# Moving the addition of 1e-9 to the softmax sums from VectorE to GpSimd, between the steps of its rotation, with new orders on all engines

## The diff under test

Three things are done.

1. The addition leaves `invert` on DVE. POOL does it as `add_tiny`, a TENSOR_TENSOR of `sums` and a new tile `tiny` (128 x 5, filled with 1e-9 by a memset at the start), between the two multiplications of a rotation and its combining steps. There it waits for E4 of the head in question (`expd`). DVE's reciprocal waits for `sum_plus` as before, which POOL now counts.
2. `scale_x` in turn `it` now takes heads `2*it-4` and `2*it-3`, one turn later than before, and stands behind the weights' high part. On SP the `sums_back` of the even head moves from the start of the turn behind V, weights, q and k.
3. The order strings of PE, ACT and DVE change.

```diff
-    ORDER = steps("T0 S0 T1 P0 S1 T2 V0 T3 V1 S2 T4 V2 T5 P1 S3 T6 V3 T7 S4 V4 V5 V6 V7")
-    ACT_ORDER = steps("H0 H1 v0 P0 P1 E0 H2 P2 H3 E1 H4 O0 H5 P3 E2 H6 H7 E3 O1 E4")
-    DVE_ORDER = steps("M0 I0 L1 M1 P0 L2 P1 P2 M2 L4 O0 L5 M3 P3 L6 L7 M4 O1")
+    ORDER = steps("S0 T0 T1 P0 S1 T2 V0 S2 T3 V1 V2 T4 T5 P1 S3 V3 T6 T7 V4 V5 S4 V6 V7")
+    ACT_ORDER = steps("H0 H1 E0 P0 H2 P1 P2 E1 H3 v0 O0 H4 H5 P3 E2 H6 H7 E3 O1 E4")
+    DVE_ORDER = steps("M0 I0 L1 M1 L2 P0 P1 P2 M2 O0 L4 L5 M3 P3 L6 L7 M4 O1")
...
             def slots(it, w=None, first=0, tiles=1, more=True, start=False):
                 if not start:
-                    sums_back(it, -2)
                     next_v(it, 0)
                 if w is not None:
                     load_w1(w, it, first, tiles)
                 if more:
                     next_qk(it, 0)
                 if not start:
+                    sums_back(it, -2)
                     sums_out(it, -1)
                     sums_back(it, -1)
...
+            def add_tiny(it, i, kk):
+
+                if isinstance(it, int) and it * 2 + kk < 0:
+                    return
+                pool.wait_ge(expd, upto(it, kk, NT, NT))
+                g.tensor_tensor(inverted[:, i, D:D + NT], sums[:, i, :], tiny[:, :], ALU.add).then_inc(sum_plus, 1)
...
                 g.tensor_tensor(times_sin[:, :, :, :], raw_qk[i][:, :, :, :], both(sin), ALU.mult).then_inc(rope_step, 1)
+                if not first:
+
+                    add_tiny(it, 1 - i, kk - 3)
                 pool.wait_ge(rope_step, upto(it, kk - 1, 2, 2))
...
                 rotate(it, 0, 2, False)
                 split_w1_hi(it, n)
+                if scaling:
+                    scale_x(it - 2)
                 split_v(it, 0, 0)
                 pool.wait_ge(w_hi, it + 1)
                 rotate(it, 1, 3, False)
                 split_w1_lo(it)
-                if scaling:
-                    scale_x(it - 1)
                 split_v(it, 1, 1)
...
             def invert(it, i, kk):
 
-                dve.wait_ge(expd, upto(it, kk, NT, NT))
                 me = inverted[:, i, D:D + NT]
-                d_.tensor_scalar(me, sums[:, i, :], 1e-9, None, ALU.add).then_inc(sum_plus, 1)
                 dve.wait_ge(sum_plus, upto(it, kk, 1, 1))
                 d_.reciprocal(me, me).then_inc(sum_inv, 1)
```

More of the change, by code:

```diff
@@ L171, in attention_rwkv_mixer @@
         sums = r("sums", [P, 2, NT])
+        tiny = r("tiny", [P, NT])
         inverted = r("inverted", [P, 2, P])
@@ L527, in slots @@
                 split_w1_lo(it)
-                if scaling:
-                    scale_x(it - 1)
                 split_v(it, 1, 1)
             slots(0, 1, False)
-            with pool.Fori(1, N_WV) as it:
+            slots(1, 1, False)
+            with pool.Fori(2, N_WV) as it:
                 slots(it, it, True)
@@ L537, in _, with piece_of_wv @@
             last = HEADS // 2 - 1
-            split_v(last, 0, 0)
-            for n in range(last, HALF_UNITS):
+            def piece_of_wv(n):
                 split_w1_hi(n, N_WV)
@@ L542, in _ @@
                 split_w1_lo(n)
[L543 to L547, removed]
+            add_tiny(last, 1, -1)
+            scale_x(last - 2)
+            split_v(last, 0, 0)
+            piece_of_wv(last)
+            add_tiny(last, 0, 0)
+            scale_x(last - 1)
+            split_v(last, 1, 1)
+            piece_of_wv(last + 1)
+            add_tiny(last, 1, 1)
+            for n in range(last + 2, HALF_UNITS):
+                piece_of_wv(n)
+                if n == last + 3:
+                    scale_x(last)
             for n, (size, sources, hi, lo, _) in enumerate(TOK_UNITS):
@@ L1141, in _ @@
             d_.memset(sums[:, :, :], 1.0)
+            d_.memset(tiny[:, :], 1e-9)
             d_.memset(inverted[:, :, :], 0.0)
```

## The computation

```python
q_rot, k_rot = rotate(q), rotate(k)          # x1*cos - x2*sin, x1*sin + x2*cos
scores = q_rot @ k_rot.T / sqrt(D)
scores = scores - max(scores)
attn = exp(scores)
attn = attn / (sum(attn) + 1e-09)            # the 1e-09 of this change
attn_out = attn @ v
x = attn_out, heads side by side             # then a gated layer and a token and channel mixer
```

## Baseline

| what | value |
|---|---|
| median of 3 runs | 1021.89 us (1019.54 to 1022.29) |
| the profiled execution, its own time | 1021.8 us |
| its span | 1020.0 us |
| PE busy (matmul) | 982.3 us, 96% |
| PE weight loads | 923.4 us, 91% |
| DVE busy | 618.0 us, 61% |
| ACT busy | 533.5 us, 52% |
| POOL busy | 298.2 us, 29% |
| chain that ended last | PE 84%, DVE 5%, ACT 5%, issue 4% |

### One profiled run, no edit

The page is one execution under the profiler, slowest core; times in us unless marked ns, Lnnn a source line. Parts: engine busy times, 40 slices in busy tenths (PEclk is TensorE's granted clock), DMA queues, the critical chain, the costliest instruction groups (busy, mean ns, idle before and its releaser), DMA issues.

```text
span 1020.0 us, 21144 instructions
## 1 busy us (share of the span) xinstructions
PE 982.3 (96%) x7008; PEld 923.4 (91%) x7008; DVE 618.0 (61%) x1202; ACT 533.5 (52%) x1280; POOL 298.2 (29%) x291
## 2 busy tenths in 40 slices
PE   4999999999999989999999999999999999999997
PEld 4888888888888889999999998879999999999997
DVE  5998998999899879876678663553122221221220
ACT  3999999999999964444444443542112121131120
POOL 6777777678777322000000001350000000000000
PEclk9999999999999999999999999999999999999999
DMA  4223223222221010000000001310000000000000
GB/s 104 64 75 84 77 73 102 75 74 60 54 60 48 26 61 2 1 0 0 0 0 0 0 0 62 124 62 1 17 8 24 1 23 23 0 23 23 0 23 23
DMA packets 72958, 37.71 MB, mean 37 GB/s; under 512 B 63168, under 2 KB 64224, under 8 KB 72928
## 3 DMA queue, kind: packets, MB, share of 16 engines
q1 hardware_dynamic: 72640, 37.00, 13.1%
q10 hardware_dynamic: 288, 0.33, 0.1%
HBM read 32.51 MB, written 4.80 MB: 37 GB/s over the span
## 4 chain that ended last, share of the span: by engine, by line
PE 84%; DVE 5%; ACT 5%; issue 4%; DVEq 0%; DMA 0%; ACTq 0%; SPq 0%
PE psum L645 20%; PE psum L647 19%; PE psum L646 19%; PE psum L613 7%; PE psum L595 6%; PE psum L633 5%; PE psum L627 4%; DVE inverted L1090 1%; ACT o_lo L867 1%; ACT probs L847 1%; PE psum L584 1%; PE psum L733 1%; PE psum L809 1%; DVE pT_lo L1084 1%; PE psum L579 1%
## 5 line engine op out<-in xcount | busy, mean ns | idle before, releaser
L1016 ACT ACTIVATE h_hi<-psum 128x288 fp32r<-128x288 f32 x96 | 39.4, 410 | 245.9 <-PE psum L647 245.9
L613 PE MATMUL psum<-ident,probs 128*128 128x128 f32 x800 | 134.7, 280 | 9.9 <-DVE pT_lo L1084 6.8
L1067 DVE TENSOR_REDUCE neg_max<-psum 128x1 f32<-128x576 f32 (+1 forms) x160 | 120.0, 750 | 12.9 <-PE psum L595 11.0
L613 PEld LDWEIGHTS psum<-ident,probs 128*128 128x128 f32 x800 | 95.0, 142 | 35.0 <-DVE pT_lo L1084 15.6
L1259 DVE SCALAR_TENSOR_TENSOR h_lo<-psum,h_hi 128x288 fp32r<-128x288 f32 x96 | 43.9, 457 | 125.9 <-ACT h_hi L1016 125.9
L847 ACT ACTIVATE probs<-psum,neg_max 128x576 f32<-128x576 f32 (+1 forms) x160 | 118.2, 738 | 3.8 <-DVE neg_max L1067 1.4
L645 PE MATMUL psum<-u_hi,wc_hi 128*128 128x288 f32 x384 | 114.4, 298 | 0.2 <-DVEq L1253 0.2
L645 PE MATMUL psum<-h_hi,wc_hi 128*128 128x288 f32 x384 | 113.7, 296 | 0.0
L646 PE MATMUL psum<-u_lo,wc_hi 128*128 128x288 f32 x384 | 113.4, 295 | 0.0
L646 PE MATMUL psum<-h_lo,wc_hi 128*128 128x288 f32 x384 | 113.4, 295 | 0.0
L647 PE MATMUL psum<-u_hi,wc_lo 128*128 128x288 f32 x384 | 113.0, 294 | 0.0
(11 more groups left out here) (131 smaller groups left out, 2792.3 us busy)
## 6 DMA issues: line engine op xcount, KB each, us to landing
stage_w<-in_moe_w_ch_dram SPq DMA_DIRECT2D x8, 768.0 KB, 4.4
rb<-sum_rows SPq DMA_DIRECT2D x32, 144.0 KB, 2.9
out_dram<-stage_out SPq DMA_DIRECT2D x8, 576.0 KB, 3.7
raw_qk<-in_q_dram SPq DMA_DIRECT2D x32, 128.0 KB, 2.3
raw_qk<-in_k_dram SPq DMA_DIRECT2D x32, 128.0 KB, 2.3
raw_v<-in_v_dram SPq DMA_DIRECT2D x32, 128.0 KB, 2.2
w_raw<-in_moe_w_k_dram SPq DMA_DIRECT2D x4, 512.0 KB, 3.6
w_raw<-in_moe_w_v_dram SPq DMA_DIRECT2D x4, 512.0 KB, 3.5
```

The costliest lines, as they stand in the source:

```text
L613: ins = t.transpose(bank[:, at:at + P], probs[i][:, tile, at_key:at_key + P], ident[:, :])
L1016: a.activation(h2_hi[:, f, :], psum[:, f % 4, 0:HALF], ACT.Relu).then_inc(h2_hi_ready, 1)
L1067: d_.tensor_reduce(neg_max[0:m, at:at + 1], score_banks[at][0:m, :, 0:HALF], AX.XY, ALU.max, negate=True).then_inc(maxed, 1)
```

## A guess before measuring

Bound taken: each slot's chain of ACT from O1 to H5, DVE's L5 to L7, then PE. Slots save 6.4 us, start 0.3, last slot 0.1: 6.8 us off 1021.8, forecast 1015.0 us, range 1009 to 1019.

## On the chip

New time over old: 0.9967, so close to no change.

The changed kernel took 1017.74 us (median of 7 runs, 1016.53 to 1019.7); beside it the kernel before took 1021.19 (7 runs, 1019.22 to 1022.29). The ratio is 0.9967, 95% interval 0.9955 to 0.9979: faster by 0.33%, 3.4 us. The forecast was 1015.0, and the gain is half of the 6.8 us that it foresaw. The profiled execution of the changed kernel took 1019.7 us, the longest of its seven, with a span of 1017.9; that of before took 1021.8 with 1020.0.

What follows compares the result with a forecast made beforehand.

Steps and rivals of the forecast that it cites:

- The addition's cost: Addition leaving DVE: 11 stalled slots go from about 10.87 to 10.49 us, 4.3 us; on POOL it takes 0.19 us.
- The slot away from the turn: Loop slots not following a turn of the loop, cut from O1 to O1: 10.43 us each, 14 of them.
- The joints on ACT: Hand-overs between steps in ACT's stretch from O1 to H5's end: new order makes it 7.15 instead of 7.27 us.
- The slot at the turn: The 15 slots following a turn of the loop: H0 waits 0.24 us, slot 10.67 against 10.77 us.
- L4 now waits behind O0 on DVE and pushes L5 to 0.10 after H5: DVE's new order in each loop slot: L5 starts 0.10 us after H5, a part of the slot's chain.
- The last slot: Last slot, behind the loop: the addition of 0.39 us is off DVE, 0.1 us gained.
- The start: First slot: E0 ahead of the preparing steps lets it end about 0.3 us earlier.
- The sum: Whole kernel: 6.4 us less in the loop plus start and last slot, together 6.8 us off 1021.8, giving 1015.0 us.
- upper bound of 9.5 us: Whole kernel: the saving if the turn of the loop costs nothing more either, 9.5 us (1012).
- A: Rival: DVE is the bound, so all the addition's 20.8 us comes back, 1001 us; chance 0.14 for under 1011.
- B: Rival: new orders make H0 and H1 0.15 us late per slot, losing 4.4 of 6.8 us, 1019.4; chance 0.14.
- C: Rival: POOL's addition comes late, DVE stands at the reciprocal, 14 us lost less 6.8 gained, 1029 us; chance 0.06.

Runs made afterwards that it cites:

- experiment 1: Kernel before with the addition left out, DVE taking the reciprocal of the sums themselves: 1016.94 us, ratio 0.9958 to the kernel before.
- experiment 5: Kernel of experiment 4 with PE's order beginning T0 S0 T1 instead of S0 T0 T1: 1015.23 us, ratio 0.9945 to the kernel before.
- experiment 4: Changed kernel with POOL's last three weight pieces split in the two slots before the last one, none in the last: 1015.66 us, ratio 0.9945.
- experiment 2: Changed kernel with the three order strings of the kernel before: 1019.56 us, ratio 0.9984 to the kernel before.
- experiment 3: Kernel before with only the three new order strings, the addition still on DVE: 1017.54 us, ratio 0.9964.
- experiment 10: Kernel of experiment 4 with the addition on POOL behind the rotation's combining steps instead of ahead of them: 1017.72 us, ratio 0.9958.
- experiments 6: Kernel of experiment 5 with V's split on ACT (v0) moved behind H6, V3 on PE and split_v on POOL moving with it: 1005.35 us, ratio 0.985.
- experiment 9: Kernel of experiments 6 with the addition back on DVE as TENSOR_SCALAR, POOL neither adding nor waiting for E4: 1018.09 us, ratio 0.9964.
- experiment 12: Kernel of experiment 9 with POOL's wait for E4 put back, the addition staying on DVE: 1007.73 us, ratio 0.9876.
- experiment 11: Kernel of experiment 9 without the addition, DVE taking the reciprocal of the sums: 1004.91 us, ratio 0.9848.

## Review

### Why the prediction was right, and where it was not

**The addition's cost.** Right. Its stalls were worth 4.3 us by the prediction. Leaving it out saves 4.6 us in all (experiment 1), and 4.1 in the trace's loop. On POOL it takes 0.20 us (0.19 predicted), waits 2.2 us for E4 ahead of it (2 predicted), and is never waited for in the loop.

**The slot away from the turn.** Right to 0.01: 7.15 + 0.11 + 2.67 + 0.51 = 10.44 against 7.15 + 0.10 + 2.68 + 0.51 = 10.43. The joints on ACT gained what was said.

**The slot at the turn.** 10.77 instead of 10.67. H0 was late, by 0.18 us where 0.24 was said, and O1 to H5's end took 7.37 us. The step that failed is "L4 now waits behind O0 on DVE and pushes L5 to 0.10 after H5", used for both kinds of slot. At the turn it is 0.23. DVE's row ran 0.12 us later behind H5 in the slots with a turn before the change as well; the prediction left that out. 15 times 0.10 is 1.5 us, of which 0.5 came back, since the first and the last of the slots that I had counted as turns took 10.55 and 10.44: 307.11 us against 306.1. Experiment 5 shows that the new orders can reach 10.67, without H0's wait.

**The last slot.** This is the term that failed most: "in the last slot the addition of 0.39 us is off DVE, 0.1 us" gained. It cost 2.16 us in the profiles and 3.2 against a last slot as in experiment 4. POOL's program was placed in the loop only. Behind the loop the wait for E4 (2.80 us) pushed weight pieces under DVE instructions, one of which was held for 1 us, PE waited 1.6 us longer, and its clock fell lower. Either part of the change does this alone: the last slot is 19.01 us by the move (experiment 2) and 19.78 by the orders (experiment 3). The prediction knew the hold from the earlier trace rows but looked for it at the addition alone.

**The start.** Said 0.3 us earlier, 0.71 later in these two profiles, but this cannot be read from one of each: kernels with the same start began their second full slot at 44.52 (experiment 4) and 45.98 us (the changed kernel). 0.42 of the 0.71 were there before any changed step, in the first rotation on DVE, which waited for q and k (5.53 against 5.11 us).

**The sum.** Against the profiled 1019.7 us the forecast of 1015.0 was 4.7 short: start 1.0, loop 1.0, slot 30 0.2, last slot 2.3, the rest 0.2. The median of the runs lies 2.7 over it. Two smaller things in the prediction's working were off and changed nothing. The additions that it called short (18) were held in part too, up to 0.68 us in slots at the turn, at no cost. And its upper bound of 9.5 us is 10.4 by its own slot of 10.43 us 29 times and 0.4 us outside the loop.

**The rivals.** A fell by experiment 1. B did not come: none of the 29 slots got longer by the orders, and H0's wait at the turn, 0.1 us by experiment 5, is all there is of it. C is right as a mechanism (experiment 10, 0.5 to 1.4 us in the first slot) and far from deciding in the loop.

**Which part did it.** The prediction booked 4.3 us to the move and 2.1 to the orders. The runs say that they overlap. The orders alone remove the long stalls and give 1017.54 us, the move alone gives 1019.56, both 1017.74. That the loop's total came within 1 us is no proof of this split, since whoever had booked the stalls to the orders would have had the same total. The move first pays where the rest of the slot is short: there it is about 12 us against an addition on DVE with POOL's phase as it falls (experiments 6 and 9), and about 2.6 us against one with POOL's wait put back (experiment 12). That the change's own orders hide its own point could have been read from the prediction's placing of POOL and DVE, had the addition been left on DVE in it.

### What to carry to other kernels

When two engines share something, price the phase between them and not the instruction: the same 0.17 us addition cost 4.6 us in one order, about nothing in another (experiment 3), and about 12 us in a third, and a bare wait on the other engine got most of that back. Once a chain is found that reproduces a slot to 0.05 us, look for work in it that may stand elsewhere (0.36 us of ACT here, 10 us in all) before removing work that only brushes it. And place a change in the written-out head and tail of a loop as carefully as in its body: here two fifths of the loop's gain was lost there.

### What was not expected of the hardware

Two DVE instructions of the same 5 columns behave differently beside GpSimd. The addition is held to the end of GpSimd's running instruction in both its forms, TENSOR_SCALAR and TENSOR_TENSOR (698 and 721 ns mean). The reciprocal is held in none of the 14 traces (185 to 191 ns mean, 196 at most), even when it begins inside a GpSimd instruction (experiment 11). Both TENSOR_SCALAR and RECIPROCAL read one tensor in SBUF, so the number of inputs alone does not tell the two apart; why they differ, no run here shows. The Trainium skill (SBUF — State Buffer, SBUF: two separate sides) says that the shared port pair is an exclusive lock against DVE operations in a 2-port mode or with two SBUF inputs, and that whichever engine starts first keeps it for the whole instruction. The traces agree: in experiment 9 the addition's 0.89 us end with POOL's 0.89, and the mixing instruction with two SBUF inputs went from 0.46 to 1.51 us and ended 0.31 us after POOL's. They also agree in the other direction, where POOL's cast at 355.44, behind DVE's mixing, took 0.84 us instead of the 0.61 of its neighbours.

The Trainium skill's rule that elementwise work stays on DVE (GPSIMD Engine Reference, 3.1 Elementwise) holds by the instruction (0.20 us on POOL against 0.17 on DVE) and fails by the kernel (1005.35 against 1018.09 us, and 1007.73 with POOL's wait put back).

PE's granted clock can fall behind a stretch with gaps, but does not always: with the same waits of PE in the last slot (0.60 and 1.18 us) it stayed at 1.00 in experiment 4 and was 0.66 from 355 to 360 us in experiment 5, in a slot that was 1.1 us longer:

```profile
355.00:360.00 5.00, 4.67 (x22) 4.42 (x23) 2.28 (x6) 2.20 (x7) 0.00 (x0) 0.66 0.09 33
```

Why one run falls and another does not stays open.
